# Pooled attention and a feed-forward network: scores of q and k as three products of high and low parts, and the ninth block and small scores placed ahead of the attention product

### What is the reference?

```python
# q, k, v: (4, 8, 1152, 64) float32; S = 1152, D = 64
q_pool = q.reshape(B, H, S // 2, 2, D).mean(axis=3)             # 576 queries per head
scores = (1 / sqrt(D)) * matmul(q_pool, k.transpose(0, 1, 3, 2))
scores = scores - max(scores, axis=-1, keepdims=True)
attn = exp(scores)
attn = attn / (sum(attn, axis=-1, keepdims=True) + 1e-09)
attn_out = matmul(attn, v)
x = attn_out.transpose(0, 2, 1, 3).reshape(B * S // 2, H * D)   # 2304 x 512
h = x @ w_in                                                    # w_in 512 x 2048
g = maximum(h, 0) + alpha * minimum(h, 0)
return g @ w_out                                                # w_out 2048 x 512
```

### Which lines change?

q and k are split once per head into a high part in fp32r and the rest in fp32r. The split is done on GpSimd, for the first head on VectorE and ScalarE, and for the second partly so. Each score product becomes three fp32r products (high by high, high by low, low by high) that accumulate in PSUM, on row halves for the big scores and on one half for the small ones. The MIX tile, with zero gaps put into q by the host, adds the terms of both heads over the whole 128 rows. q and k come through one raw buffer each, released after the split. On PE the small scores and the ninth transposed block are moved ahead of the product with v. On DVE the row maximum is taken one step earlier, at the end of a step, and two scalings are moved. On ACT the cut exponential stands ahead of the copy. Several buffers of the feed-forward network now share memory with those of q and k.

```diff
--- before.py
+++ after.py
...
+    NQ = NKEY // 2
+    QCOLS = q.shape[3]
...
+    TILE_Q = [[(0, 0)], [(1, 0)], [(0, P)], [(1, P)], [(0, 320), (1, 256)],
+              [(0, 448)], [(1, 448)], [(0, 576)], [(1, 576)]]
...
-        k_f = [sb(f"k_f{i}", [P, NKEY]) for i in range(4)]
-        k_end = [sb(f"k_end{i}", [P, 2, P]) for i in range(4)]
-        q_raw = sb("q_raw", [P, 2, NQ])
-        q_f = [sb(f"q_f{i}", [P, NQ]) for i in range(4)]
+        k_raw = sb("k_raw", [P, NKEY])
+        k_hi = [sb(f"k_hi{i}", [P, NKEY], F32R) for i in range(4)]
+        k_lo = [sb(f"k_lo{i}", [P, NKEY], F32R) for i in range(4)]
+        q_raw_flat = sb("q_raw", [P, 2 * QCOLS])
+        q_raw = q_raw_flat[:, :].rearrange("p (a c) -> p a c", a=2)
+        q_hi = [sb(f"q_hi{i}", [P, QCOLS], F32R) for i in range(4)]
+        q_lo = [sb(f"q_lo{i}", [P, QCOLS], F32R) for i in range(4)]
...
+        k_raw1 = pt_flat[:, 0:NKEY]
+        q_raw1 = pt_flat[:, NKEY:NKEY + 2 * QCOLS].rearrange("p (a c) -> p a c", a=2)
+
+
+        wi_raw = [k_raw[:, i * DM:(i + 1) * DM] for i in range(2)]
+        wo_raw = [q_raw_flat[:, i * DM:(i + 1) * DM] for i in range(2)]
+        wi_hi = [k_hi[0][:, i * DM:(i + 1) * DM] for i in range(2)]
+        wi_lo = [k_lo[0][:, i * DM:(i + 1) * DM] for i in range(2)]
+        wo_hi = [k_hi[1][:, i * DM:(i + 1) * DM] for i in range(2)]
+        wo_lo = [k_lo[1][:, i * DM:(i + 1) * DM] for i in range(2)]
+        g_hi = [k_hi[2][:, i * DM:i * DM + TOK] for i in range(2)]
+        g_lo = [k_lo[2][:, i * DM:i * DM + TOK] for i in range(2)]
...
+            def load_qk(head):
+                sp.wait_ge(q_raw_free, 1).then_inc(q_raw_free, -1)
+                load_q(head, q_raw, q_raw_in)
+                sp.wait_ge(k_raw_free, 1).then_inc(k_raw_free, -1)
+                load_k(head, k_raw, k_raw_in)
...
-            load_q(0, False), load_k(0, 0)
-            load_q(1), load_k(1, 1)
...
+            load_q(0, q_raw, q_first_in[0]), load_k(0, k_raw, k_first_in[0])
+            load_k(1, k_raw1, k_first_in[1]), load_q(1, q_raw1, q_first_in[1])
+            load_qk(2), load_qk(3)
...
-            def sum_q(i):
-                pool.wait_ge(q_raw_in, 32).then_inc(q_raw_in, -32)
-                nc.gpsimd.tensor_tensor(q_raw[:, 0, :], q_raw[:, 0, :], q_raw[:, 1, :], ALU.add).then_inc(pool_self, 1)
-                pool.wait_ge(pool_self, 1).then_inc(pool_self, -1)
-                nc.gpsimd.tensor_scalar(q_f[i][:, :], q_raw[:, 0, :], QSCALE, 1.0, ALU.mult,
+            def split_q(i, raw, done):
+                pool.wait_ge(done, 32).then_inc(done, -32)
+                nc.gpsimd.tensor_tensor(raw[:, 0, :], raw[:, 0, :], raw[:, 1, :], ALU.add).then_inc(pool_self, 1)
+                pool.wait_ge(pool_self, 1).then_inc(pool_self, -1)
+                nc.gpsimd.tensor_scalar(raw[:, 0, :], raw[:, 0, :], QSCALE, 1.0, ALU.mult,
                                         ALU.mult).then_inc(pool_self, 1)
                 pool.wait_ge(pool_self, 1).then_inc(pool_self, -1)
+                nc.gpsimd.tensor_copy(q_hi[i][:, :], raw[:, 0, :]).then_inc(pool_self, 1)
+                pool.wait_ge(pool_self, 1).then_inc(pool_self, -1)
+                nc.gpsimd.tensor_tensor(q_lo[i][:, :], raw[:, 0, :], q_hi[i][:, :].bitcast(F32),
+                                        ALU.subtract).then_inc(pool_self, 1)
+                pool.wait_ge(pool_self, 1).then_inc(pool_self, -1)
                 pool.sem_inc(q_ready[i], 1)
+
+            def split_qk(i):
+                split_q(i, q_raw, q_raw_in)
                 pool.sem_inc(q_raw_free, 1)
-
-            def sum_pair(g):
-                pool.wait_ge(q_free[g], 1).then_inc(q_free[g], -1)
-                sum_q(2 * g), sum_q(2 * g + 1)
+                pool.wait_ge(k_raw_in, 32).then_inc(k_raw_in, -32)
+                nc.gpsimd.tensor_copy(k_hi[i][:, :], k_raw[:, :]).then_inc(pool_self, 1)
+                pool.wait_ge(pool_self, 1).then_inc(pool_self, -1)
+                nc.gpsimd.tensor_tensor(k_lo[i][:, :], k_raw[:, :], k_hi[i][:, :].bitcast(F32),
+                                        ALU.subtract).then_inc(pool_self, 1)
+                pool.wait_ge(pool_self, 1).then_inc(pool_self, -1)
+                pool.sem_inc(k_ready[i], 1)
+                pool.sem_inc(k_raw_free, 1)
+
+            def split_pair(g):
+                pool.wait_ge(qk_free[g], 1).then_inc(qk_free[g], -1)
+                split_qk(2 * g), split_qk(2 * g + 1)
...
@@ -351,10 +385,11 @@
 
             def step(s, pair, left=2):
                 t, g = s % TILES, s // TILES % 2
+                if left > 0:
+                    exponential_cut(s + 1)
                 act.wait_ge(tr_ready[0], 1).then_inc(tr_ready[0], -1)
                 nc.scalar.activation(pt_half(t, 0), half_columns(slot_ps[0][:, :]), ACT.Copy).then_inc(slot_free[0], 1)
                 if left > 0:
-                    exponential_cut(s + 1)
                     exponential(s + 1)
...
+            act.wait_ge(k_first_in[0], 32).then_inc(k_first_in[0], -32)
+            nc.scalar.activation(k_hi[0][:, :], k_raw[:, :], ACT.Copy).then_inc(k_hi_done, 1)
+            act.wait_ge(k_first_in[1], 32).then_inc(k_first_in[1], -32)
+            nc.scalar.activation(k_hi[1][:, :], k_raw1, ACT.Copy).then_inc(k_hi_done, 1)
...
@@ -455,22 +493,22 @@
 
             def step(s, pair, left=2):
                 t, g = s % TILES, s // TILES % 2
-                if left > 0:
-                    row_max(s + 1)
+                if t == 0 and pair is not None:
+                    dve.wait_ge(x_sb_free, 1).then_inc(x_sb_free, -1)
+                    scale(0)
+                if t == 5 and pair is not None:
+                    scale(1)
+                    dve.sem_inc(v_free[1 - g], 1)
                 dve.wait_ge(tr_ready[1], 1).then_inc(tr_ready[1], -1)
                 nc.vector.tensor_copy(pt_half(t, 1), half_columns(slot_ps[1][:, :])).then_inc(slot_free[1], 1)
                 if t in INVERT:
                     invert(INVERT[t])
                 if t == 5 and pair is not None:
                     x_high(pair + (0 if s < 2 * TILES else 1))
-                if t == 4 and s >= TILES:
-                    scale(1)
-                    dve.sem_inc(v_free[1 - g], 1)
-                if t == 8:
-                    dve.wait_ge(x_sb_free, 1).then_inc(x_sb_free, -1)
-                    scale(0)
                 dve.wait_ge(ninth_ready, 1).then_inc(ninth_ready, -1)
                 nc.vector.tensor_copy(pt_ninth(t), ninth_columns(t)).then_inc(slot_free[1], 1)
+                if left > 1:
+                    row_max(s + 2)
...
+            raw = q_raw[:, 0, :]
+            dve.wait_ge(q_first_in[0], 32).then_inc(q_first_in[0], -32)
+            nc.vector.tensor_tensor(raw, raw, q_raw[:, 1, :], ALU.add).then_inc(dve_self, 1)
+            dve.wait_ge(dve_self, 1).then_inc(dve_self, -1)
+            nc.vector.tensor_scalar(raw, raw, QSCALE, 1.0, ALU.mult, ALU.mult).then_inc(dve_self, 1)
+            dve.wait_ge(dve_self, 1).then_inc(dve_self, -1)
+            nc.vector.tensor_copy(q_hi[0][:, :], raw).then_inc(dve_self, 1)
+            dve.wait_ge(dve_self, 1).then_inc(dve_self, -1)
+            nc.vector.tensor_tensor(q_lo[0][:, :], raw, q_hi[0][:, :].bitcast(F32),
+                                    ALU.subtract).then_inc(q_ready[0], 1)
+            dve.wait_ge(k_hi_done, 1)
+            nc.vector.tensor_tensor(k_lo[0][:, :], k_raw[:, :], k_hi[0][:, :].bitcast(F32),
+                                    ALU.subtract).then_inc(dve_self, 1)
+            dve.wait_ge(dve_self, 1).then_inc(dve_self, -1)
+            dve.sem_inc(k_ready[0], 1)
+            dve.sem_inc(q_raw_free, 1)
+            dve.sem_inc(k_raw_free, 1)
+            dve.wait_ge(k_hi_done, 2).then_inc(k_hi_done, -2)
+            nc.vector.tensor_tensor(k_lo[1][:, :], k_raw1, k_hi[1][:, :].bitcast(F32),
+                                    ALU.subtract).then_inc(k_ready[1], 1)
...
             row_max(0)
+            row_max(1)
...
+            def score_terms(s):
+
+                g = s // TILES % 2
+                for h, col in TILE_Q[s % TILES]:
+                    i = 2 * g + h
+                    for qp, kp in ((q_hi[i], k_hi[i]), (q_hi[i], k_lo[i]), (q_lo[i], k_hi[i])):
+                        yield qp, kp, slice(col, col + P)
+
             def small_scores(s):
-                t, b, g = s % TILES, s % 2, s // TILES % 2
-                at, end = END[b]
-                for h, first, m, to in SOURCE[t]:
-                    ins = nc.tensor.matmul(s_ps[to:to + m, S_AT[b] + at:S_AT[b] + at + P],
-                                           q_f[2 * g + h][:, first:first + m], k_end[2 * g + h][:, end, :],
-                                           start=True, stop=True)
+                b = s % 2
+                at = END[b]
+                terms = list(score_terms(s))
+                for j, (qp, kp, cols) in enumerate(terms):
```

(93 more changed lines are left out.)

19 lines of the change are left out of this document (8 added, 11 removed).

### What did one profiled run look like?

One profiled execution on the slowest core, in us unless ns is written; L12 is line 12 of the kernel. 1 busy time (PEld: TensorE's weight loads), 2 busy tenths in 40 slices (PEclk: granted clock), 3 DMA queues, 4 the chain that ended last, 5 costly groups with the idle time before them and its releaser, 6 DMA issues. The chain is left out here.

```text
span 991.4 us, 20910 instructions
## 1 busy us (share of the span) xinstructions
PE 894.2 (90%) x6896; PEld 625.5 (63%) x6896; DVE 516.5 (52%) x836; ACT 417.6 (42%) x963; POOL 213.3 (22%) x182
## 2 busy tenths in 40 slices
PE   3788888888888888888888889999999999999997
PEld 1444444444444444444444479999999999999996
DVE  2665665666666666656656644444444444444442
ACT  2555555555555555555555532222322222322222
POOL 2102111111211111121110032233333333332220
PEclk9999999999999999999999999999999999999999
DMA  7434423513533351342342011122142222422111
GB/s 175 117 83 105 106 67 77 124 48 78 123 88 83 77 124 48 77 124 73 80 96 67 1 55 64 63 63 64 56 126 63 63 64 63 128 64 63 63 42 64
DMA packets 36366, 79.57 MB, mean 80 GB/s; under 512 B 5360, under 2 KB 9456, under 8 KB 36336
## 3 DMA queue, kind: packets, MB, share of 16 engines
q1 hardware_dynamic: 33936, 74.48, 29.0%
q10 hardware_dynamic: 2400, 4.72, 1.4%
HBM read 74.46 MB, written 4.72 MB: 80 GB/s over the span
## 5 line engine op out<-in xcount | busy, mean ns | idle before, releaser
L432 DVE TENSOR_REDUCE neg_max<-s_ps 128x1 f32<-128x1152 f32 x144 | 195.5, 1358 | 20.9 <-DVEq L431 19.1
L355 ACT ACTIVATE pt<-slot_ps 128x512 f32<-128x512 f32 x144 | 86.0, 597 | 251.2 <-ACTq L354 251.2
L567 PE MATMUL pv_ps<-pt,v_f 128*64 128x256 f32 (+1 forms) x1152 | 170.1, 415 | 0.0
L581 PE MATMUL slot_ps<-ident,e_sb 64*128 64x64 f32 x2304 | 103.3, 228 | 72.3 <-PEq L576 72.3
L526 PE MATMUL s_ps<-k_f,q_f 64*128 64x512 f32 (+1 forms) x640 | 161.8, 625 | 5.0 <-PEq L537 5.0
L348 ACT ACTIVATE e_sb<-s_ps,neg_max 128x1024 f32<-128x1024 f32 x144 | 159.2, 1105 | 0.0
L581 PEld LDWEIGHTS slot_ps<-ident,e_sb 64*128 64x128 f32 x2304 | 87.6, 139 | 96.4 <-issue 96.4
L567 PEld LDWEIGHTS pv_ps<-pt,v_f 128*64 128x64 f32 x1152 | 73.8, 136 | 109.6 <-issue 81.5
L473 DVE COPY pt<-slot_ps 128x128 f32<-128x128 f32 x144 | 42.0, 292 | 174.0 <-DVEq L472 174.0
L610 PE MATMUL slot_ps<-x_hi,wi_hi 128*128 128x384 f32 x384 | 129.5, 337 | 1.1 <-PEq L606 1.1
L610 PE MATMUL slot_ps<-x_lo,wi_hi 128*128 128x384 f32 x384 | 129.5, 337 | 0.0
(11 more groups left out here) (46 smaller groups left out, 1046.4 us busy)
## 6 DMA issues: line engine op xcount, KB each, us to landing
q_raw<-in_q SPq DMA_DIRECT2D x64, 288.0 KB, 4.6
k_f<-in_k SPq DMA_DIRECT2D x64, 288.0 KB, 4.2
wi_raw<-in_w_in SPq DMA_DIRECT2D x48, 256.0 KB, 2.6
wo_raw<-in_w_out SPq DMA_DIRECT2D x48, 256.0 KB, 2.6
v_f<-in_v SPq DMA_DIRECT2D x32, 288.0 KB, 3.1
out<-pt ACTq DMA_DIRECT2D x6, 768.0 KB, 4.9
k_end<-in_k SPq DMA_DIRECT2D x64, 32.0 KB, 4.0
alpha_sb<-in_alpha SPq DMA_DIRECT2D x1, 8.0 KB, 4.7
```

The lines of the kernel that those rows point to most:

```text
L355: nc.scalar.activation(pt_half(t, 0), half_columns(slot_ps[0][:, :]), ACT.Copy).then_inc(slot_free[0], 1)
L432: nc.vector.tensor_reduce(out=neg_max[:, b:b + 1], in_=s_ps[:, S_AT[b]:S_AT[b] + NKEY], op=ALU.max, axis=AX_X, negate=True).then_inc(max_r ...
L567: ins = nc.tensor.matmul(pv_ps[h * D:(h + 1) * D, 0:n], v_f[2 * g + h][:, a, :], pt[:, a, at:at + n], start=(a == 0), stop=(a == KT - 1))
L581: ins = nc.tensor.transpose(slot_ps[i][:, a * HALF:(a + 1) * HALF], e_sb[rows, at:at + P], ident[rows, rows])
```

### How long did it take before?

| what | value |
|---|---|
| median of 3 runs | 993.85 us (993.22 to 993.98) |
| the profiled execution's own time | 994.09 us |
| span of its core in the profile | 991.4 us |
| mean granted TensorE clock (share of full speed) | 0.998 |
| PE busy | 894.2 us (90%) |
| DVE busy | 516.5 us (52%) |
| ACT busy | 417.6 us (42%) |
| POOL busy | 213.3 us (22%) |
| DVE row maximum, L432, 128x1152, x144 | mean 1358 ns |
| ACT copy of transposed blocks, L355, x144 | mean 597 ns |
| ACT large exponential, L348, x144 | mean 1105 ns |
| POOL sum of q, L272, 128x576, x32 | mean 1404 ns |

### What happened to the run time?

Run time went down by 2.7%.

| | before | after |
|---|---|---|
| median of 4 runs | 993.8 us (993.22 to 993.98) | 967.32 us (964.65 to 968.07) |
| span of the profiled execution | 991.4 us | 961.9 us |

The ratio is 0.973, 95% interval 0.971 to 0.9749: 26.5 us faster, where 58 us had been forecast, and outside the stated range. These lines are from the page of the kernel after: the span, then busy time, share and instructions of each engine, the granted clock in 40 slices, and the group of the transposes (xcount | busy us, mean ns | idle before).

A forecast was written before the change was run, and what follows sets the result against it. The prediction took PE's own order, with the ninth block's copy exposed, as the bound. A mean saving of 0.42 us over 144 attention steps, 60 us, with the start within 3 us either way, gave 936 us, range 912 to 965.

The forecast's parts named there:

- price for the split: Big scores: three fp32r products save 0.18 us per PE-bound step; MIX up to 0.7 us more; start within 3 us.
- saving of the new order: Before the next transposes: the ninth block's copy hides under the product, 0.91 us becomes 0.45, saving 0.46 per PE-bound step.
- clipped steps: Attention steps: a loop through row maximum and exponentials holds steps near 3.15 us, so short ones save less; mean saving 0.42.
- PE's order bounds the kernel before: Attention steps: PE's own order is the bound, with the ninth block's copy exposed; PE idles 0.49 us per step before transposes.
- The big scores as three fp32r products take 0.85 us instead of 1.03: Big scores on PE: three passes on concurrent row halves, 3 x 0.24 us plus fill, saving 0.18 us.
- strongest way to a slower end: Big scores: row halves do not overlap, weight loads stand open, 2.0 us, about 1,010 us in all; chance of slower 0.03.
- MIX costs up to 0.7 us more per pair: Scores of the MIX tile on PE: six pairs of products, up to 0.7 us more.
- The chain from the copy of the ninth block through the row maximum and the exponentials: Ninth copy, row maximum 1.36, cut exponential 0.6, ACT copy 0.6, large exponential 1.3: spans two steps, holds them near 3.15 us.
- GpSimd has time for the split: GpSimd: its work grows to about 21 us per pair, against 31 us available.
- The start costs within 3 us either way: Start of the kernel: its cost changes by no more than 3 us in either direction.

### Why was the prediction right in direction and wrong in size?

The main cause of the measured gain is the new order of the instructions. With it alone, and fp32 products as before, the kernel took 947.4 us against 993.6 before on the same chip: 46 us faster. Splitting q and k into high and low parts alone made it 999.7 us, slower than before. Both together took 967.3 us. The time was forecast at 936 us (912 to 965), a gain of 58 us; 26.5 us came.

The step of the forecast that failed is its price for the split. It counted 0.18 us gained in each step that PE bounds, nothing for the small scores, and up to 3 us at the start. On top of the new order the split in fact cost 19.9 us. In the profiles, which show 15.8 us of it, the steady steps lose 0.06 us each, 8.0 us together, and the start and the first pair cost 7.7. The saving of the new order was put too high as well: 0.46 us for a step that PE bounds, where with it alone the steady steps took 0.34 us less than before. What the forecast took off for clipped steps and MIX, down to a mean of 0.42 us, did not make up for both; 0.28 us came.

Below, a step is one tile of 128 query rows, and there are nine to a pair of heads, numbered 0 to 8; step 2 computes the scores of the MIX tile. Steady pairs are the second to the fifteenth.

Point by point:

- *PE's order bounds the kernel before, and the wait for the copy of the ninth block stands open in every step.* Right. PE's idle time before the transposes fell from 57.5 to 9.7 us between 60 and 520 us, and to 9.8 us with the order alone.
- *The big scores as three fp32r products take 0.85 us instead of 1.03, and each PE-bound step keeps 0.18 us of that.* The size was about right: in the changed kernel's timeline the three pairs of products follow each other by 0.31 and 0.23 us (302.73, 303.04, 303.27), so they hold PE for about 0.8 us, against 1.01 us for the fp32 ones in the trace of the new order alone (244.35 to 245.36). That the steps keep the difference failed. Against the order alone, steps 0 and 3 take the same with the split (3.18 and 3.43 us), steps 5 and 7 are 0.15 to 0.17 us shorter, and steps 1, 4 and 2 are longer by 0.16, 0.17 and 0.64 us. The small scores also became three products: 0.45 us from the first of them to the ninth transpose (300.35 to 300.80), against 0.32 to 0.37 us with the fp32 product and the same order (248.54 to 248.86 and 245.36 to 245.73). The forecast had left them out of the price of the split, and they lie in the loop named below. Its strongest way to a slower end, that products on the two row halves would not overlap and the big scores take 2.0 us, did not come: 0.8 us.
- *MIX costs up to 0.7 us more per pair.* About right against fp32 products in the same order (0.64 us), and too small against a tile with one head's products. It is six pairs of big products and six small ones where other tiles have three, and with the second head's products left out, step 2 fell from 3.95 to 2.95 us in every steady pair. The whole cost, 16.7 us, is from two kernels without GpSimd's steady split (966.8 and 950.1 us); with it the same cut gave only 7.4 us.
- *The chain from the copy of the ninth block through the row maximum and the exponentials spans two steps and holds steps near 3.15 us.* Near in length, but in most steps not the chain that binds. There is one that closes within a single step: the row maximum of a tile (1.36 us), its cut exponential (0.46 with the read of its sum), the small scores of the next tile, which go into the same PSUM columns, the ninth transpose behind them on PE, its copy, and the next row maximum behind that on DVE. From one row maximum to the next the timeline of the changed kernel shows 3.27 us (298.26, 301.53, and again 304.80); with the order alone it was 3.10 (246.44, 249.54). The read behind the cut exponential ends at 300.20 and at 303.47, and the small scores start 0.15 us later each time (300.35, 303.62); this distance is 0.14 to 0.15 us in steps 1, 3, 4, 5 and 8 of every steady pair, as of a wait that ends there, and 0.43 us or more in steps 0, 2 and 7. With the row maximum cut to 0.76 us and nothing changed on PE, step 1 lost 0.32 us, step 3 0.45 and step 4 0.19, and the steady pairs 13.8 us in all. The forecast's chain may still hold the transposes of steps 4 and 5: they start 0.45 us after the large exponential's last read in all steady pairs, with PE idle for 0.09 and 0.52 us before them (305.06 to 305.50 in the timeline). Both chains hold the row maximum, so shortening it doesn't tell them apart there. The one-step loop was there to be seen in the diff: the wait for the cut exponential now stands ahead of the ninth transpose.
- *GpSimd has time for the split, 21 us of work per pair against 31.* Right in the steady pairs: with that work left out from the fifth head on, the kernel took 966.8 us, and the steady pairs 454.8 us against 455.5.
- *The start costs within 3 us either way.* The start itself cost 2.0 us. But the first pair was not in the sum, and it took 37.8 us, 4.0 more than before and 5.5 more than with the order alone.

Much of the first pair is a matter of PE's clock. These windows (us, then busy time and instructions of PE, PEld, DVE, ACT and POOL, granted clock, DMA share, GB/s) cover most of it in the changed kernel, and then the whole of it in the changed kernel and with the order alone:

```profile
25.00:27.80 2.80, 1.70 (x25) 1.46 (x26) 1.79 (x3) 1.56 (x4) 2.20 (x3) 1.00 0.16 26
27.90:34.60 6.70, 6.09 (x42) 5.06 (x38) 2.73 (x4) 3.73 (x10) 4.93 (x3) 0.50 0.77 188
34.70:41.40 6.70, 4.57 (x55) 3.28 (x54) 4.84 (x7) 3.14 (x9) 5.81 (x4) 1.00 0.83 244
41.60:48.30 6.70, 5.66 (x35) 3.41 (x34) 4.26 (x7) 3.00 (x8) 0.23 (x1) 0.50 0.46 117
```

```profile
21.90:59.70 37.80, 32.33 (x296) 23.04 (x293) 22.95 (x32) 19.04 (x46) 20.98 (x16) 0.82 0.39 102
```

```profile
19.70:52.00 32.30, 26.52 (x264) 14.08 (x263) 22.39 (x32) 18.90 (x46) 6.22 (x6) 1.00 0.54 130
```

From 27.9 to 34.6 and from 41.6 to 48.3 us the clock stands at 0.50, 1.2 GHz. Before the first fall PE had been idle for 1.10 us (until 26.76), before the second for 1.11 us (until 39.52). The step with MIX's scores (5.7 us, against 3.95 in the steady pairs) and step 5 (5.6, against 3.80) fall into these stretches. The Trainium skill, page "TensorE: Matmul & The Clock Gate", section "What's actually happening", says that the clock knows only the half and the full rate and that activity releases the lower one; the two levels here agree. With the order alone the first pair took 32.3 us at a clock of 1.00, although PE was idle for up to 1.40 us at a time there:

```profile
33.94 0.72 PE L585 MATMUL slot_ps<-ident,e_sb 64*128 64x64 f32 x16 [1.40 <-PEq L580]
```

So the length of the idle stretches doesn't explain the fall. All six kernels that split q and k ran a part of their first pair at the half rate, by the granted clock or by the distance of their products (last section), and the two that don't split (the one before, and the order alone) show a clock of 1.00 in theirs; what in the split brings it on stays open.

Added up in the profiled executions, the split on top of the new order costs 961.9 - 946.1 = 15.8 us: 2.2 at the start, 5.5 in the first pair, and 8.0 in pairs 2 to 15, or 0.57 us per pair, nearly the 0.64 us of MIX. The medians differ by 19.9 us. Three of the four executions of the changed kernel have spans of 964.0 to 965.6 us, up to 3.7 us over the profiled one. They have no trace. The kernel without GpSimd's later split does the same work in its first pair, and there it took 41.1 us, 3.3 more than in the changed kernel's profile, so the first pair is where such a difference can lie; that it does is not shown.

For the forecast: the steady gain was 0.28 us per step and not 0.42, which is 20 us over 144 steps, and the start and the first pair make up most of the rest.

### What carries over to other kernels?

When an order of instructions is changed, draw the new loop of waits through all engines, link by link, and ask in how many steps it closes: here a wait for the cut exponential, moved ahead of the ninth transpose, made a loop of 3.27 us. In steps 1, 3 and 4, where it bound, the step fell by 0.19 to 0.45 us with the row maximum cut to 0.76 us and PE's work the same. Price a change of number format on the small and odd tiles as well as on the big ones; against fp32 products in the same order, three products of parts made four of the nine steps of a pair shorter, by 0.43 us together, and the step of the odd tile alone 0.64 us longer. And when a change has two parts, the part that is cheap to undo is worth timing alone: the order without the split was 20 us better than both.

### What did the runs show of the hardware?

A DVE instruction that adds two row sums of four or five columns took 152 to 158 ns in the kernel before, with the new order alone, and in the changed kernel without GpSimd's steady split. It took up to 856 ns in the changed kernel, 1,762 ns there with the row maximum halved, and 2,182 ns with the second head's products of MIX left out. In the last of these kernels one such addition ended with the GpSimd subtraction that was running (431.65 and 431.62 us). The Trainium skill, page "SBUF — State Buffer", section "Who interferes with whom", says that a DVE instruction with two SBUF inputs contends with a GpSimd instruction that reads SBUF, and calls such contention an exclusive lock; this trace agrees, with the numbers above. In the changed kernel it cost almost nothing: 966.8 us without GpSimd's steady split is the same time. With MIX cut (the second head's products left out), where the steps had shifted against GpSimd's work, it cost 9.8 us (959.9 against 950.1), and the executions lay further apart, 957.0 to 962.0 us against 949.3 to 952.0.

In the longest case PE's clock fell right behind it. The addition held DVE until 109.56 us, PE was idle for 1.38 us before its next transposes, and the granted clock went from 1.00 to 0.50. Two rows of the timeline with MIX cut, and two windows of the same trace (columns as above):

```profile
107.38 2.18 DVE L488 SCALAR_TENSOR_TENSOR sum_eps<-row_sum 128x5 f32<-128x5 f32 x1
...
110.28 0.68 PE L649 MATMUL slot_ps<-ident,e_sb 64*128 64x64 f32 x15 [1.38 <-PEq L644]
```

```profile
109.00:111.20 2.20, 0.92 (x20) 0.94 (x22) 2.05 (x4) 0.00 (x0) 0.53 (x1) 1.00 0.00 0
111.20:118.00 6.80, 6.70 (x40) 3.85 (x37) 3.96 (x7) 3.48 (x9) 1.40 (x1) 0.50 0.66 185
```

The granted clock in the records did not tell all of PE's speed. In the first pair of the changed kernel without GpSimd's later split the column reads 1.00 from 27 to 50 us, and yet pairs of 512-column products follow each other by 0.42 to 0.43 us (28.15, 28.57; 32.14, 32.57, 32.99), the same distance as in the changed kernel's trace where its clock reads 0.50 (31.45, 31.88). In the changed kernel's steady pairs it is 0.23 us (303.04, 303.27). That first pair took 41.1 us. With MIX cut the record reads 1.00 over the same window too, and the products follow each other by 0.42 to 0.43 us there as well (28.34, 28.77; 44.32, 44.74). The window's row, and two rows of the timeline:

```profile
27.00:50.00 23.00, 20.65 (x147) 15.96 (x144) 12.62 (x18) 10.21 (x25) 11.86 (x8) 1.00 0.63 167
```

```profile
28.15 0.66 PE L597 MATMUL s_ps<-k_lo,q_hi 64*128 64x512 f32 x2
28.57 0.66 PE L597 MATMUL s_ps<-k_hi,q_lo 64*128 64x512 f32 x2
```
